# Leaving out the state update of the last attention chunk

**Profiler page.** How to read it: one execution, slowest core, us unless ns; L and a number is a source line. 1 busy time by engine, 2 the same in 40 slices (tenths; PEclk the granted TensorE clock), 3 DMA queues, 4 the chain that set the end, 5 groups by cost and what they waited for, 6 DMA issues and landing times.

```text
span 1094.2 us, 15214 instructions
## 1 busy us (share of the span) xinstructions
PE 1057.0 (97%) x5734; PEld 922.3 (84%) x5734; DVE 498.0 (46%) x824; ACT 567.8 (52%) x846; POOL 1.6 (0%) x13
## 2 busy tenths in 40 slices
PE   3986999999999999999999999999999999999997
PEld 2974888889889888888888888888888888888887
DVE  5789754555466466546245334232232332332221
ACT  8687775675675668566358555233332342332222
POOL 0000000000000000000000000000000000000000
PEclk9888999999999999999999999999999999999999
DMA  7146627052724445261704231010100100100000
GB/s 264 51 148 167 174 66 189 2 166 51 189 77 113 133 84 152 65 159 54 192 28 146 71 102 29 1 59 1 38 20 0 58 0 0 58 0 0 29 1 31
DMA packets 60099, 86.64 MB, mean 79 GB/s; under 512 B 3985, under 2 KB 49553, under 8 KB 60049
## 3 DMA queue, kind: packets, MB, share of 16 engines
q1 hardware_dynamic: 60048, 85.98, 27.4%
HBM read 60.68 MB, written 25.29 MB: 79 GB/s over the span
## 4 chain that ended last, share of the span: by engine, by line
PE 93%; ACT 3%; DMA 1%; DVE 1%; ACTq 1%; issue 0%; SPq 0%; DVEq 0%
PE ps L1348 61%; PE ps L1557 14%; PE ps L1375 3%; PE ps L1393 3%; PE ps L1392 3%; PE ps L1396 2%; PE ps L1377 1%; DMA kring<-k_scr 1%; PE ps L1479 1%; PE ps L1446 1%; PE ps L1460 0%; PE ps L1417 0%; PE ps L1436 0%; PE ps L1427 0%; DMA a<-in_a_first 0%
## 5 line engine op out<-in xcount | busy, mean ns | idle before, releaser
L1170 DVE TENSOR_TENSOR act_b<-act_a,ps 128x512 f32<-128x512 f32 x72 | 49.5, 688 | 255.0 <-ACT act_a L788 254.9
L788 ACT ACTIVATE act_a<-ps 128x512 f32<-128x512 f32 x72 | 43.0, 597 | 235.3 <-PE ps L1348 235.3
L1139 DVE TENSOR_TENSOR act_lo<-act_b,act_hi 128x512 fp32r<-128x512 f32 x96 | 66.4, 692 | 177.8 <-ACT act_hi L741 177.5
L1348 PE MATMUL ps<-act_hi,wo_hi 128*128 128x512 f32 x288 | 118.8, 413 | 10.8 <-DVE act_lo L1139 8.4
L1348 PE MATMUL ps<-x_hi,wi_hi 128*128 128x512 f32 x288 | 114.3, 397 | 1.5 <-DVE x_lo L1129 1.5
L1348 PE MATMUL ps<-act_hi,wo_lo 128*128 128x512 f32 x288 | 113.7, 395 | 0.0
L1348 PE MATMUL ps<-x_hi,wi_lo 128*128 128x512 f32 x288 | 113.6, 394 | 0.0
L1348 PE MATMUL ps<-x_lo,wi_hi 128*128 128x512 f32 x288 | 113.5, 394 | 0.0
L1348 PE MATMUL ps<-act_lo,wo_hi 128*128 128x512 f32 x288 | 112.9, 392 | 0.0
L732 ACT ACTIVATE act_a<-ps 128x512 f32<-128x512 f32 x96 | 57.3, 596 | 106.1 <-PE ps L1348 104.5
L1557 PE MATMUL ps<-w_hi,act_lo 128*128 128x384 f32 x288 | 97.0, 337 | 0.0
(11 more groups left out here) (211 smaller groups left out, 2007.3 us busy)
## 6 DMA issues: line engine op xcount, KB each, us to landing
a<-in_a_rows SPq DMA_DIRECT2D x12, 768.0 KB, 5.9
q_scr<-qst SPq DMA_DIRECT2D x20, 390.0 KB, 3.0
qring<-q_scr SPq DMA_DIRECT2D x40, 195.0 KB, 7.4
qk<-in_qk_rows SPq DMA_DIRECT2D x10, 768.0 KB, 6.7
k_scr<-m SPq DMA_DIRECT2D x20, 384.0 KB, 3.4
kring<-k_scr SPq DMA_DIRECT2D x40, 192.0 KB, 7.8
vring<-in_v_rows SPq DMA_DIRECT2D x24, 192.0 KB, 6.4
x_dram<-xt SPq DMA_DIRECT2D x6, 768.0 KB, 6.5
```

The source lines that it names most:

```text
L788: act.activation(act_a[:], ps[:, ps_g + j % 2], ACT.Silu).then_inc(silu_done, 1)
L1139: dve.tensor_tensor(act_lo[:, j % 2], act_b[:, j % 2], f32(act_hi[:, j % 2]), ALU.subtract).then_inc(g_ready, 1)
L1170: dve.tensor_tensor(act_b[:, j % 2], act_a[:], ps[:, ps_v + j % 2], ALU.mult).then_inc(gated, 1)
L1348: done = pe.matmul(out_ap, w_, x_, start=flags[0] and i == 0, stop=flags[1] and i == n - 1)
```

**Old kernel.**

| | before |
|---|---|
| median of 3 runs | 1097.3 us (1096.3 to 1098.46) |
| the profiled execution: its time, its span | 1095.87 us, 1094.2 us |
| mean granted TensorE clock | 0.988 |
| TensorE busy | 1057.0 us, 97% |
| ScalarE busy | 567.8 us, 52% |
| VectorE busy | 498.0 us, 46% |
| PE's share of the chain that ended last | 93% |
| of it at L1348 and L1557 | 61%, 14% |
| at L1375, L1377 | 3%, 1% |
| at L1392, L1393, L1396 | 3%, 3%, 2% |

**Reference program.**

```python
B, H, S, D = 4, 8, 768, 48
for t in range(S):
    ar, ai = a_re_n[:, :, t, :, None], a_im_n[:, :, t, :, None]
    kv = einsum('bhd,bhe->bhde', k[:, :, t], v[:, :, t])
    S_re, S_im = ar * S_re - ai * S_im + kv, ar * S_im + ai * S_re
    y[:, :, t] = einsum('bhd,bhde->bhe', q[:, :, t], S_re)
x = y.transpose(0, 2, 1, 3).reshape(B * S, H * D)          # 3072 x 384
x = square(relu(x @ w_in)) @ w_out                         # 384 -> 2048 -> 384
xn = x / sqrt(mean(x * x) + 1e-6) * rms_g
out = (silu(xn @ w_gate) * (xn @ w_val)) @ w_out2          # 384 -> 1536 -> 384
```

**Patch.** For the last chunk (n = CH - 1 = 5) TensorE no longer turns the keys and makes no products of keys and values, ScalarE no longer copies the turned keys, and VectorE does not touch the state. The waits on these are dropped or moved to the last value that their semaphores reach; the second to fourth load of the chunk's values waits for the copied outputs instead of the state. TensorE's loop covers passes 3 and 4, and pass 5 is straight code.

```diff
--- before.py
+++ after.py
@@ -190,6 +190,10 @@
 
         return (4, 3, 5 + g % 2) if isinstance(n, int) and n == 0 else (ps_s, ps_k, ps_y)
 
+    def is_last(n):
+
+        return isinstance(n, int) and n == CH - 1
+
     def turn_bank(n):
 
         return 0 if isinstance(n, int) and n == 0 else ps_s
@@ -432,7 +436,10 @@
 
     def load_values(sp, n, b):
 
-        sp_wait(sp, state_ready, NG * n + GB * (b - 1))
+        if is_last(n) and b > 0:
+            sp_wait(sp, y_copied, NG * n + GB * (b - 1))
+        else:
+            sp_wait(sp, state_ready, NG * n + GB * (b - 1))
         sp.dma_start(vring[:, b % 2], v_rows[n, b]).then_inc(ring_in[b % 2], 16)
 
     def load_ring(sp, n, b):
@@ -827,7 +834,8 @@
                     act_unit(act, c, u, step)
                 if attend:
                     if j in SK:
-                        act_keys(act, n, SK.index(j))
+                        if not is_last(n):
+                            act_keys(act, n, SK.index(j))
                     if j == N1 - 1:
                         act_split_xt(act, n)
                         act_split_x(act, n, B - 1)
@@ -838,7 +846,7 @@
 
                         act.wait_ge(good_ready, 1)
                         act.wait_ge(xt_ps, B * CH)
-                        act.wait_ge(state_ready, NG * CH)
+                        act.wait_ge(state_ready, NG * (CH - 1))
                     if j == FIRST_NORM:
                         act_square_x2(act, 0)
                     if j == FIRST_NORM + 1:
@@ -1191,7 +1199,8 @@
                     dve_unit(dve, c, u, step)
                 if attend:
                     if j - 1 in SK:
-                        dve_state(dve, n, SK.index(j - 1))
+                        if not is_last(n):
+                            dve_state(dve, n, SK.index(j - 1))
                 for c, u, step in steps_at("DVE", j + 0.25, n, chunks):
                     dve_unit(dve, c, u, step)
                 if attend:
@@ -1362,7 +1371,10 @@
             pe.wait_ge(ring_in[s], 80 * (U * (n - 1) + b // 2) + 80 + 32)
 
         pe.wait_ge(masked, gi)
-        pe.wait_ge(keys_turned, gi)
+        if not is_last(n):
+            pe.wait_ge(keys_turned, gi)
+        elif g == 0:
+            pe.wait_ge(keys_turned, NG * n)
         if isinstance(n, int) and (n, g) == (1, 0):
             pe.wait_ge(y_copied, NG)
             pe.wait_ge(state_ready, NG)
@@ -1372,26 +1384,31 @@
             pe.wait_ge(x_ready, B * n)
         s_bank, k_bank, _ = banks(n, g)
         for h in range(HG):
-            pe.matmul(ps[:, s_bank, h * P:(h + 1) * P], kring[0:KR, s, h0 + h], qring[0:KR, s, h0 + h, 0:P], start=True, stop=True)
-        for h in range(HG):
-            done = pe.transpose(ps[:, k_bank, h * KR:(h + 1) * KR], kring[0:KR, s, h0 + h], ident[0:KR, 0:KR])
+            done = pe.matmul(ps[:, s_bank, h * P:(h + 1) * P], kring[0:KR, s, h0 + h], qring[0:KR, s, h0 + h, 0:P], start=True, stop=True)
+        if not is_last(n):
+            for h in range(HG):
+                done = pe.transpose(ps[:, k_bank, h * KR:(h + 1) * KR], kring[0:KR, s, h0 + h], ident[0:KR, 0:KR])
         done.then_inc(scores_ps, 1)
 
     def pe_outputs(pe, n, g):
         gi, b = NG * n + g, g // GB
         s, h0 = b % 2, (g % GB) * HG
         pe.wait_ge(masked, gi + 1)
-        pe.wait_ge(keys_turned, gi + 1)
+        if not is_last(n):
+            pe.wait_ge(keys_turned, gi + 1)
 
         pe.wait_ge(y_copied, gi)
-        pe.wait_ge(state_ready, gi)
+        if not is_last(n):
+            pe.wait_ge(state_ready, gi)
+        elif g == 0:
+            pe.wait_ge(state_ready, NG * n)
         y_bank = banks(n, g)[2]
         for h in range(HG):
             v_h = vring[:, s, (h0 + h) * D:(h0 + h + 1) * D]
             o = ps[:, y_bank, h * D:(h + 1) * D]
             pe.matmul(o, qring[0:KR, s, h0 + h, 0:P], state[0:KR, (g * HG + h) * D:(g * HG + h + 1) * D], start=True, stop=False)
-            pe.matmul(o, probs[:, g % 2, h * P:(h + 1) * P], v_h, start=False, stop=True)
-        for h in range(HG):
+            done = pe.matmul(o, probs[:, g % 2, h * P:(h + 1) * P], v_h, start=False, stop=True)
+        for h in range(0 if is_last(n) else HG):
             v_h = vring[:, s, (h0 + h) * D:(h0 + h + 1) * D]
             done = pe.matmul(ps[0:KR, y_bank, GW + h * D:GW + (h + 1) * D], ktok[:, g % 2, h], v_h, start=True, stop=True)
         done.then_inc(y_ps, 1)
@@ -1644,8 +1661,9 @@
         pe_turn(pe, 0, 3, 0)
         iteration(1, True)
         iteration(2, True)
-        with pe.Fori(3, CH) as n:
+        with pe.Fori(3, CH - 1) as n:
             iteration(n, True)
+        iteration(CH - 1, True)
         iteration(CH, False)
         pe.wait_ge(w_lo, N_FIRST + N_SECOND)
```

**Predicted.** TensorE was taken to bound the kernel where the change acts. Per group 0.68 + 0.36 = 1.04 us, 8.3 us for eight groups, so 1097.3 - 8.3 = 1089.0 us, between 1087.2 and 1091.5.

**Effect.** Run time went down by 0.77%.

| | before | after |
|---|---|---|
| median of five runs | 1098.46 us (1096.3 to 1100.34) | 1090.36 us (1087.65 to 1092.86) |
| ratio after / before | | 0.9923, 95% interval 0.9899 to 0.9948 |
| the profiled execution: its time, its span | 1095.87 us, 1094.2 us | 1092.86 us, 1091.1 us |
| pass 5 (see below) | 96.81 us | 88.54 us |

A forecast was written before the change was run, and what follows sets the result against it.

The forecast's parts named there:

- the products of keys and values: Last chunk, TensorE, L1396: eight weight loads per group of four heads, 0.68 us a group from 547.18 to 547.86.
- TensorE as the limit: Stretch with most of the last chunk's attention: TensorE busy 104.00 of 104.00 us, so each instruction removed should shorten the run.
- the turns of keys: Last chunk, TensorE, L1377: four weight loads per group of four heads, 0.36 us a group from 548.75 to 549.11.
- ScalarE's and VectorE's removed work: Last chunk: dropped key copy and two state operations, worth nothing by itself; ScalarE already waits 23.9 us for TensorE's products.
- The forecast's reason that these engines do not become the limit: Last chunk: the shorter slot does not make ScalarE or VectorE the limit, because they lose work in the same slots.
- The neighbours closing up without a gap: TensorE, last chunk: full 8.3 us won unless a product now following a different one starts less closely; no size given.
- the later stages only moving: Stages after the last chunk's attention only begin earlier; no gain or loss of their own.
- The rival, gaps from the now straight code of the pass: Last chunk's pass: two gaps in each of 16 steps lose 12.8 us, giving 1101.8 us; slower by over 0.2%: 0.02.
- The forecast's price for such a gap: TensorE near the last chunk's pass: 0.4 us, read from the one straight-code gap found near it.
- The time, 1089.0 us: Whole kernel: 1097.3 us less 8.3 us; faster by over 0.2% given 0.94.

**Why the prediction was right.**

The main cause is that TensorE's queue was the limit throughout the last attention pass (pass 5) and lost 8.27 us of work there: the turns of the keys and the products of keys and values. With these two batches alone left out of the kernel before, and every copy, state update and wait kept, that pass took 88.54 us against 96.81, just as with the whole change. With both batches put back into the changed kernel it took 96.81 us, and the kernel 0.9994 (0.9978 to 1.0011) of the time before.

- TensorE as the limit: right. It was busy for all of the stretch that covers the pass before (96.70 of 96.70 us) and after (89.00 of 89.00), at a granted clock of 1.00, and the whole of what left its queue was time won.
- The forecast priced each batch by the distance from its first weight load to the next batch's: 0.68 us a group for the products of keys and values and 0.36 us for the turns of keys, 8.3 us in all. Right: into the changed kernel, the products put back alone cost 5.42 us over eight groups (0.68 each), the turns put back alone 2.84 us (0.36 each). The sum of recorded matmul durations would have been far off: before, a turn lasts 246 ns and a group has four, 0.98 us against the 0.36 that they cost, because successive matmuls overlap. The distance between the starts of weight loads was the right measure.
- ScalarE's and VectorE's removed work (the copies of the turned keys and the updates of the state) as worth nothing: right, as with only TensorE's part left out the pass took the same 88.54 us. The forecast's reason that these engines do not become the limit, that they lose work in the same slots, was not needed: in that run they lost none and still did not hold TensorE up.
- The neighbours closing up without a gap, and the later stages only moving: right. The scores behind the outputs still take 0.89 us, and pass 6, which follows, took 68.14 us against 68.18.
- The rival, gaps from the now straight code of the pass: it did not come. With both batches put back, the pass takes as straight code the 96.81 us that it takes as a loop. The forecast's price for such a gap, 0.4 us, was also too high: the row it is read from is idle time of the weight loads, and the matmuls show no gap there. The wide products around that place start 0.43 us apart (576.36 and 576.79 us before) where their neighbours start 0.23 apart, so it cost 0.20 us, two small products included.
- The time, 1089.0 us against a measured 1090.36: the forecast subtracted 8.3 us from a median of three runs, 1097.3 us. Five runs of the same kernel gave 1098.46, from which the same sum would have been 1090.2, and 13 runs gave 1099.12. So the base accounts for 1.2 of the 1.4 us. That the medians of whole runs differ by 8.1 us, so close to 8.3, is in part luck, as single runs of one kernel scatter by 5 us; what confirms the sum is the 8.27 us of the pass.

The Trainium skill, page "TensorE: Matmul & The Clock Gate", section "LDWEIGHTS (loading the stationary operand)", says that a weight load takes the number of its columns over 1.2, in ns, whatever the contraction. (In a row such as `LDWEIGHTS 128*96` the second number is the weight columns; in `MATMUL 128*96 128x48` the last one is the moving columns.) An estimate by that rule is 107 ns for 128 columns and 80 ns for 96. The trace agrees on the products, within 5 ns: the eight loads of the scores (128 columns) span 0.89 us, 111 ns each, and the eight of keys and values (96 columns, the change's main term) 0.68 us, 85 ns each. The four turns of keys have 128 weight columns too and came at 0.36 us, 90 ns each, below the rule; there the measurement decides. Their matmuls have 96 moving columns. The turns of queries in the opening have it the other way round, 96 weight columns and 128 moving ones, and came at 0.44 us, 110 ns each: for turns the spacing here went with the moving columns.

**What to carry to other kernels.**

Where one engine's queue has no idle time over a stretch, work taken out of that queue is won in full, and what the other engines no longer do is worth nothing: price the former by the distance between the starts of its instructions (0.68 and 0.36 us a group here), not by their durations. For the narrow float32 products of this kernel that distance went with the weight columns: with 48 moving columns each, a product with 96 weight columns cost 85 ns a load (keys and values) and one with 128 cost 110 a load (the outputs, 0.22 us for two loads), and the scores, 128 moving columns on 128 weight columns, 111. And when single executions scatter by nearly as much as the effect, compare a mark inside the program: the profiled spans differed by 3.1 us, the pass in question by 8.27 us, and passes 2 to 4, untouched, by no more than 0.01 us.

**What the runs showed of the hardware that was not expected.**

The kernel before scatters by 5.5 us over 13 runs (1096.23 to 1101.75). Where such scatter lies is seen by comparing the traces of the six kernels: pass 1 begins between 75.53 and 80.26 us and lasts 111.47 to 113.87 us, while passes 2 to 4 agree within 0.01 us and what follows pass 5 within about a microsecond. The mean granted clocks of the 13 runs point the same way: the three at 0.990 to 0.992 took 1096.23 to 1098.04 us, the ten at 0.983 to 0.985 took 1098.36 to 1101.75. It isn't the whole of it, as among ten runs of the kernel with both batches put back the longest, 1103.27 us, had 0.989.

Part of the scatter is TensorE's pace in the opening. TensorE's timeline and windows before: four turns of queries (L1427) at 27.52 us, the next start at 28.37, and another such four at 40.88, the next at 41.32.

```profile
27.52 1.06 PE L1427 MATMUL ps<-ident,qst 128*96 128x128 f32 x4
28.37 1.91 PE L1446 MATMUL ps<-qring,kring 96*128 96x128 f32 x8
...
40.88 0.60 PE L1427 MATMUL ps<-ident,qst 128*96 128x128 f32 x4
41.32 1.06 PE L1446 MATMUL ps<-qring,kring 96*128 96x128 f32 x8
```

```profile
27.00:30.00 3.00, 3.00 (x16) 0.50 0.01 3
...
38.50:46.00 7.50, 7.28 (x59) 1.00 0.00 0
```

0.85 us at a granted clock of 0.50 (1.2 GHz) and 0.44 us at 1.00 (2.4 GHz). After, a batch of turns of queries still took 0.85 us at 38.82; before, the same batch took 0.68 us at 36.77 us, and the one after it 0.44:

```profile
38.82 1.06 PE L1444 MATMUL ps<-ident,qst 128*96 128x128 f32 x4
39.67 1.78 PE L1477 MATMUL ps<-vring,probs 128*128 128x48 f32 x8
41.25 1.48 PE L1480 MATMUL ps<-vring,xt 128*96 128x48 f32 x8
42.53 1.05 PE L1453 MATMUL ps<-ident,xt 128*96 128x128 f32 x4
```

```profile
38.00:45.00 7.00, 7.00 (x33) 1.00 0.00 1
```

The granted clock is given as 1.00 there, which the pace contradicts: the eight products at L1480 start 1.28 us ahead of what follows them, against 0.68 us for the same eight (L1463) at 38.27 us before. A trace whose clock row does show the lower level is that of the kernel with both batches put back, whose opening took 79.40 us:

```profile
38.21 1.06 PE L1444 MATMUL ps<-ident,qst 128*96 128x128 f32 x4
39.06 1.78 PE L1477 MATMUL ps<-vring,probs 128*128 128x48 f32 x8
```

```profile
38.00:45.00 7.00, 7.00 (x35) 0.53 0.00 1
```

There the same batch took the same 0.85 us, and the same eight products 1.28 us (40.64 to 41.92), at a granted clock of 0.53. So by its pace the array ran at the lower level until about 45 us after the change too, and the clock row of 1.00 does not hold there. The scores at 28.37 us before start at 29.00 after, 0.63 us later, and those at 41.32 start at 46.05, 4.73 us later: 4.1 of the opening's 4.7 us arose in this stretch. Why the level rose later in one execution than in another stays open.
